# Earlier start of the attention stage: gate columns behind chunk 4, longer keep-warm series, half of the key decay on ScalarE, gate products dealt 3, 2, 3, 2, 3, 2

## What was changed

- Loads: the mask comes in two halves with a semaphore each, the tables each have their own semaphore, of the table for q only chunk 1's part is loaded, and the gate's columns are issued behind chunk 4 and no longer behind chunk 3.
- Tables: ScalarE makes the table for q of chunks 2 to 5 from that of the chunk before, by one factor per feature.
- TensorE: 36 products of ones ahead of the first scores (30 before), 40 behind them (20 before), then chunk 0's product with v, the scores of chunk 1, chunk 0's state, and 20 products of ones (before: scores of chunk 1, 20 products of ones, chunk 0).
- Key decay: heads 0 to 3 on GpSimd, heads 4 to 7 on ScalarE as four scalings of 128x64.
- Dots: the number of experts multiplied on GpSimd and summed on ScalarE is 3, 2, 3, 2, 3, 2 for the six chunks of a batch entry (3, 2, 2, 2, 2, 3 before).
- VectorE makes its two constant copies behind the mask of chunk 2 and not ahead of that of chunk 0; ScalarE copies the transposed row of chunk 23 before it sums the dots of chunk 22.

```diff
     ktab = gamma[:, None] ** -np.arange(S, dtype=np.float64)
     ktab = ktab.reshape(H, n_chunk, P).transpose(2, 1, 0)
     n_tile = B * n_chunk
+    per_chunk = np.repeat(gamma ** P, Dh).reshape(n_pair, 2 * Dh).T
     small = {
+        "per_chunk": per_chunk,
         "ident": np.eye(P),
         "before": (i[:, None] < i[None, :]).astype(float),
         "lane": np.broadcast_to(i + 1.0, (P, P)),
@@ -169,12 +171,15 @@
...
         GATE_ON_PE = (0, 1, NT - 1)
-
-
-        ld_mask = sem("ld_mask")
+        KEY_ACT = 4
+
+
+        ld_mask = [sem(f"ld_mask{i}") for i in range(2)]
+        ld_ktab = sem("ld_ktab")
         ld_const = sem("ld_const")
+        ld_rows = sem("ld_rows")
         ld_gate = sem("ld_gate")
-        ld_qtab = [sem(f"ld_qtab{c}") for c in range(NCH)]
+        ld_qtab = sem("ld_qtab")
         ld_qk = [sem(f"ld_qk{i}") for i in range(RING)]
...
 
         def pool_experts(n):
-            return 3 if n % NCH in (0, NCH - 1) else 2
+            return 3 if n % NCH in (0, 2, 4) else 2
 
         def dve_dots_upto(n):
@@ -498,23 +506,20 @@
-            def load_qtab(c):
-                e.dma_start(qtab[:, c], c_qtab.rearrange("p (c a b) -> p c a b", c=NCH, a=NPAIR)[:, c]).then_inc(ld_qtab[c], 16)
             load_qk(0)
-            e.dma_start(mask[:], c_mask.rearrange("p (a b) -> p a b", a=2)).then_inc(ld_mask, 16)
+            for half in range(2):
+                e.dma_start(mask[:, half], c_mask.rearrange("p (a b) -> p a b", a=2)[:, half]).then_inc(ld_mask[half], 16)
+            load_kv(0)
+            e.dma_start(ktab[:], c_ktab.rearrange("p (a b) -> p a b", a=NCH)).then_inc(ld_ktab, 16)
+            load_qk(1)
             e.dma_start(small[:], c_small).then_inc(ld_const, 16)
-            load_kv(0)
-            e.dma_start(ktab[:], c_ktab.rearrange("p (a b) -> p a b", a=NCH)).then_inc(ld_const, 16)
-            e.dma_start(gate_rows[:], gate).then_inc(ld_const, 16)
-            load_qk(1)
-            w.wait_ge(ld_mask, 16)
-            load_qtab(1)
+            w.wait_ge(ld_mask[1], 16)
+            e.dma_start(qtab[:, 1], c_qtab.rearrange("p (c a b) -> p c a b", c=NCH, a=NPAIR)[:, 1]).then_inc(ld_qtab, 16)
             load_kv(1)
             w.wait_ge(ld_kv[0], 16)
             load_qk(2)
-            load_qtab(2)
+            e.dma_start(gate_rows[:], gate).then_inc(ld_rows, 16)
             w.wait_ge(ld_qk[1], 16)
             load_kv(2)
             w.wait_ge(ld_kv[1], 16)
                 if n + RING - 1 < NT:
                     load_qk(n + RING - 1)
                     load_kv(n + RING - 1)
-                    if n + RING - 1 < NCH:
-                        load_qtab(n + RING - 1)
+                    if n == 1:
+                        e.dma_start(gate_cols[:].rearrange("p e d -> p (e d)"), gate_c.partition_broadcast(P)).then_inc(ld_gate, 16)
-                if n == 0:
-                    e.dma_start(gate_cols[:].rearrange("p e d -> p (e d)"), gate_c.partition_broadcast(P)).then_inc(ld_gate, 16)
...
-            def outputs(n):
+            def y_product(n):
                 c = n % NCH
...
+                if c == 0:
+                    mm.then_inc(y_ready, 1)
+
+            def with_state(n):
+                c = n % NCH
+                _, _, _, v = attention_parts(n)
+                y_bank = Y_BANKS[n % 3]
                 if c > 0:
                     w.wait_ge(decayed, decays_upto(n))
                     w.wait_ge(state_kept, 2 * states_upto(n - 1))
                     for a in range(NPAIR):
                         mm = e.matmul(psum[:, y_bank, a * P:(a + 1) * P], qdec[:, n % 2, a, :], state[:, (n - 1) % 2, a, :],
                                       start=False, stop=a == NPAIR - 1, skip_group_check=True)
-                mm.then_inc(y_ready, 1)
+                    mm.then_inc(y_ready, 1)
                 if c < NCH - 1:
                     w.wait_ge(decayed, decays_upto(n))
+                    w.wait_ge(keys_by_act, (H - KEY_ACT) * states_upto(n))
...
@@ -622,18 +633,26 @@
             def gate_product(n):
                 bank = Y_BANKS[n % 3]
                 w.wait_ge(rowT_kept, gates_upto(n))
+                w.wait_ge(ld_rows, 16)
...
-            keep_busy(30, Y_BANKS[2])
+            keep_busy(36, Y_BANKS[2])
             for n in range(NT + 3):
-                if n < NT:
-                    scores(n)
-                    if n < 2:
-                        keep_busy(20, Y_BANKS[2])
-                if 1 <= n <= NT:
-                    outputs(n - 1)
+                if n == 1:
+
+                    keep_busy(40, Y_BANKS[2])
+                    y_product(0)
+                    scores(1)
+                    with_state(0)
+                    keep_busy(20, Y_BANKS[2])
+                else:
+                    if n < NT:
+                        scores(n)
+                    if 1 <= n <= NT:
+                        y_product(n - 1)
+                        with_state(n - 1)
...
-            dots = 0
+            def next_table(c):
+
+                if c == 2:
+                    w.wait_ge(ld_qtab, 16)
+                    w.wait_ge(ld_const, 16)
+                else:
+                    w.wait_ge(qtab_made, NPAIR * (c - 2))
+                for a in range(NPAIR):
+                    e.activation(qtab[:, c, a, :], qtab[:, c - 1, a, :], ACT.Copy,
+                                 scale=per_chunk[:, a:a + 1]).then_inc(qtab_made, 1)
+
+            made_dots = [0]
+
+            def decay_keys(n):
+
+                c = n % NCH
+                k = attention_parts(n)[2].rearrange("p (h d) -> p h d", h=H)
+                w.wait_ge(ld_kv[n % RING], 16 * (n // RING + 1))
+                w.wait_ge(ld_ktab, 16)
+                if n >= 2:
+                    chunk_read(w, n - 2)
+                for h in range(KEY_ACT, H):
+                    e.activation(kdec[:, n % 2, h, :], k[:, h, :], ACT.Copy,
+                                 scale=ktab[:, c, h:h + 1]).then_inc(keys_by_act, 1)
+
+            def keep_dots(m):
+                n_dve = E - pool_experts(m)
+                for x in range(n_dve, E):
+                    i = (x - n_dve) % 2
+                    made_dots[0] += 1
+                    w.wait_ge(products, made_dots[0])
+                    e.activation(product[:, i], product[:, i], ACT.Copy, accum_out=logits[:, x, m:m + 1]).then_inc(act_dots, 1)
+
             for n in range(NT + 3):
                 if 1 <= n <= NT:
                     keep_rows(n - 1)
+                if n < NT and n % NCH < NCH - 1:
+                    decay_keys(n)
+                if 1 <= n <= NCH - 2:
+                    next_table(n + 1)
                 m = n - 3
                 if m in GATE_ON_PE:
                     w.wait_ge(gate_summed, gates_upto(m))
@@ -862,17 +917,13 @@
                         w.wait_ge(gate_summed, gates_upto(m) - 1)
                     e.copy(rowT[:, m % 2].rearrange("p k i -> p (k i)"), psum[:, Y_BANKS[m % 3], :]).then_inc(rowT_kept, 1)
                     if m == NT - 1:
-                        w.wait_ge(ld_const, 48)
+
+                        keep_dots(m - 1)
                         e.mul(minus[:], ident, -1.0).then_inc(negated, 1)
                         keep_high(0)
                         keep_high(1)
-                elif 2 <= n < NT + 2:
-                    n_dve = E - pool_experts(m)
-                    for x in range(n_dve, E):
-                        i = (x - n_dve) % 2
-                        dots += 1
-                        w.wait_ge(products, dots)
-                        e.activation(product[:, i], product[:, i], ACT.Copy, accum_out=logits[:, x, m:m + 1]).then_inc(act_dots, 1)
+                elif 0 <= m < NT - 2:
+                    keep_dots(m)
 
             def split(s, layer):
                 n = load_turn(s)
@@ -952,21 +1003,22 @@
         def vector_program(e):
             w = Waits(e)
             e.memset(ones[:], 1.0).then_inc(ones_set, 1)
-            w.wait_ge(ld_const, 48)
-            e.tensor_copy(before[:], small[:, at["before"][0]:at["before"][1]])
-            e.tensor_copy(lane[:], small[:, at["lane"][0]:at["lane"][1]]).then_inc(tabs_set, 1)
 
             dots = 0
             slot_dot = [0, 0]
             for n in range(NT + 3):
                 if n < NT:
                     w.wait_ge(scored, n + 1)
-                    w.wait_ge(ld_mask, 16)
                     if n >= 2:
                         w.wait_ge(y_ready, n - 1)
                     for half in range(2):
+                        w.wait_ge(ld_mask[half], 16)
                         e.tensor_tensor(score[:, n % 2, half, :], psum[:, S_BANK + 2 * (n % 2) + half, :], mask[:, half, :],
                                         ALU.mult).then_inc(masked, 1)
+                if n == 2:
+                    w.wait_ge(ld_const, 16)
+                    e.tensor_copy(before[:], small[:, at["before"][0]:at["before"][1]])
+                    e.tensor_copy(lane[:], small[:, at["lane"][0]:at["lane"][1]]).then_inc(tabs_set, 1)
```

(15 more changed lines are left out.)

## The program it belongs to

```python
# attention: batch 4, 8 heads, 768 steps, head width 64
state = np.zeros((B, H, D, D), dtype=np.float32)
for t in range(S):
    state = gamma[None, :, None, None] * state + np.einsum('bhd,bhe->bhde', k[:, :, t], v[:, :, t])
    y[:, :, t] = scale * np.einsum('bhd,bhde->bhe', q[:, :, t], state)
# experts: cap = N // E; pairs (token, expert) are granted from the largest logit down
logits = x @ w_gate
...
for e in range(E):
    mask = assigned == e
    h = np.maximum(x[mask] @ w1[e], 0.0)
    out[mask] = h @ w2[e]
# dense layer
h = x @ w_in
g = np.maximum(h, 0.0) + np.log1p(np.exp(-np.abs(h)))
return (g @ w_out).astype(np.float32)
```

## The kernel as it stood

| | before |
|---|---|
| median of the timed runs | 1029.14 us |
| time of the profiled execution | 1036.37 us |
| its span on the core | 1034.4 us |
| granted TensorE clock, mean | 0.986 |
| PE busy | 1008.8 us (98%) |
| DVE busy | 731.7 us (71%) |
| ACT busy | 517.1 us (50%) |
| POOL busy | 159.3 us (15%) |
| bytes moved by DMA | 102.31 MB |
| gate columns, issue to landing | 11.5 us |

### Profiler output for the unedited kernel

One profiled execution on the slowest core, in us unless ns is written; L12 is line 12 of the kernel. 1 busy time (PEld: TensorE's weight loads), 2 busy tenths in 40 slices (PEclk: granted clock), 3 DMA queues, 4 the chain that ended last, 5 costly groups with the idle time before them and its releaser, 6 DMA issues.

```text
span 1034.4 us, 17048 instructions
## 1 busy us (share of the span) xinstructions
PE 1008.8 (98%) x6145; PEld 907.0 (88%) x6145; DVE 731.7 (71%) x2509; ACT 517.1 (50%) x1052; POOL 159.3 (15%) x146
## 2 busy tenths in 40 slices
PE   8999978999999999999999999999999999999997
PEld 7999944788889889988899889988998999989996
DVE  1699968897788778877887788778877643454321
ACT  1455555635463546354635463545354545453543
POOL 2699920200020002000100010001100110011001
PEclk7999989999999999999999999999999999999999
DMA  9688733610142014301330133013401351033000
GB/s 350 223 289 283 259 106 123 216 60 1 62 137 88 1 62 123 102 1 61 122 104 1 62 106 118 1 62 95 132 1 61 96 159 31 1 108 118 1 1 31
DMA packets 30276, 102.31 MB, mean 99 GB/s; under 512 B 3952, under 2 KB 4080, under 8 KB 30064
## 3 DMA queue, kind: packets, MB, share of 16 engines
q1 hardware_dynamic: 26352, 88.63, 26.2%
q0 software_dynamic: 3840, 12.59, 3.8%
HBM read 88.62 MB, written 12.58 MB: 98 GB/s over the span
## 4 chain that ended last, share of the span: by engine, by line
PE 84%; POOL 7%; DVE 5%; issue 2%; DMA 1%; ACT 0%; SPq 0%; POOLq 0%; DVEq 0%
PE psum L732 26%; PE psum L734 25%; PE psum L733 25%; POOL product L1300 4%; PE psum L594 1%; POOL kdec L1290 1%; POOL qdec L1286 1%; PE psum L725 1%; PE psum L663 1%; PE psum L580 1%; DVE hits L1020 1%; PE psum L610 1%; DMA chunk<-qkv 1%; PE psum L601 1%; PE psum L706 0%
## 5 line engine op out<-in xcount | busy, mean ns | idle before, releaser
L1232 DVE SCALAR_TENSOR_TENSOR soft<-psum,soft 128x384 f32<-128x384 f32 x128 | 71.2, 556 | 129.0 <-ACT soft L913 128.4
L732 PE MATMUL psum<-mT_hi,kept 128*128 128x384 f32 x416 | 145.5, 350 | 0.0
L734 PE MATMUL psum<-mT_hi,kept 128*128 128x384 f32 x416 | 140.1, 337 | 0.0
L733 PE MATMUL psum<-mT_lo,kept 128*128 128x384 f32 x416 | 139.9, 336 | 0.0
L909 ACT ACTIVATE soft<-psum 128x384 f32<-128x384 f32 x128 | 63.0, 492 | 133.0 <-PE psum L734 133.0
L734 PE MATMUL psum<-kept,a_lo 128*128 128x512 f32 x312 | 123.6, 396 | 0.0
L733 PE MATMUL psum<-kept,a_hi 128*128 128x512 f32 x312 | 123.1, 395 | 0.0
L732 PE MATMUL psum<-kept,a_hi 128*128 128x512 f32 x312 | 122.0, 391 | 0.0
L1313 POOL DMA_INDIRECT rows_io<-x_rows,tok x24 | 25.2, 1050 | 573.4 <-DVE tok L1198 568.5
L919 ACT CAST a_hi<-soft 128x384 fp32r<-128x384 f32 x128 | 65.7, 513 | 92.8 <-DVE soft L1232 92.8
L732 PE MATMUL psum<-xT_hi,wa_hi 128*128 128x384 f32 x256 | 89.1, 348 | 0.4 <-DVE xT_lo L1205 0.4
(11 more groups left out here) (159 smaller groups left out, 2281.9 us busy)
## 6 DMA issues: line engine op xcount, KB each, us to landing
w_raw<-w_expert SPq DMA_DIRECT2D x64, 512.0 KB, 3.7
chunk<-qkv SPq DMA_DIRECT2D x48, 512.0 KB, 6.0
w_raw<-w_mlp SPq DMA_DIRECT2D x37, 512.0 KB, 3.5
x_rows<-row SPq DMA_DIRECT2D x24, 256.0 KB, 2.9
gate_cols<-gate_c SPq DMA_DIRECT2D x1, 2048.0 KB, 11.5
qtab<-c_qtab SPq DMA_DIRECT2D x5, 256.0 KB, 6.9
mask<-c_mask SPq DMA_DIRECT2D x1, 512.0 KB, 5.4
rows_io<-x_rows,tok POOLq DMA_INDIRECT x24, 3.6
```

The source lines that it names most:

```text
L732: e.matmul(o, lh, rh, start=start, stop=False, skip_group_check=True)
L733: e.matmul(o, lh, rl, start=False, stop=False, skip_group_check=True)
L734: return e.matmul(o, ll, rh, start=False, stop=stop, skip_group_check=True)
L1232: e.scalar_tensor_tensor(out=q, in0=psum[:, work_bank(("step", s)), 0:CAP], scalar=0.0, in1=q, op0=ALU.max, op1=ALU.add).then_inc(soft_don ...
```

## On the chip

About level: a run takes 0.5% more time than it did.

The changed kernel takes 1034.97 us (median of five, 1032.73 to 1037.03) against 1029.43 us before (1028.26 to 1030.02): ratio 1.005, 95% interval 1.0035 to 1.0066, so half a per cent slower. The profiled execution of before shown above, at 1036.37 us and a mean clock of 0.986, is of a rarer kind for that kernel: of 48 later executions of it, 40 took 1028 to 1031 us at a clock of 0.990 to 0.994, three 1032.8 to 1034.1 us at 0.989 to 0.991, and five 1036.7 to 1038.9 us at 0.985.

The account below looks back on a forecast made before the run. It placed the gain in the attention stage, the first 135 us, with VectorE limiting the rate: 8 (start) + 3 (rate) + 2 (end) = 13 us, less 1 for three full engines, giving 1017 us, range 1011 to 1023.

Parts of the forecast that it names:

- The start: TensorE from 10 to 30 us: full clock instead of 0.57, and the idle stretch before it closed, 8 us less.
- ScalarE's added work: Attention stage: four short scalings a chunk on ScalarE fit into its idle time, 23.5 us of the window.
- The rate: Chunks 2 to 22: VectorE and GpSimd, both saturated, each end 3 to 4 us sooner; counted as 3 us.
- The end: Last token tile: transposed copy (0.48 us) and gate product (1.89 us) run before the last dots, 2 us less.
- The gate columns: Loads at the start: they come later, but their 11.5 us landing should still beat the first dots.
- The way to a slower time: ScalarE's decays before its sums delay GpSimd's third product, 0.9 us in each of 19 chunks: 1038 us; slower 0.05.

## Looking back

### Why the prediction was wrong

The main cause: ScalarE runs its instructions in order, and the change put four key decays and four table scalings, 2.32 us, ahead of its copy of the logits that TensorE makes for chunks 0 and 1. The products of chunks 3 and 4 with v wait for the PSUM bank that this copy frees. With the copy alone moved ahead of them the kernel took 1028.28 us and not 1034.97. Of those 6.7 us some 4.1 are the granted clock, which fell to half behind TensorE's idle time (1035.16 us, and 1031.03 us with the idle time filled by products that nothing reads), and some 2.75 the wait itself. Five extra copies ahead of the same copy took the kernel before from 1030.03 to 1038.87 us.

The Trainium skill says in "PSUM — Partial Sum Buffer", section "Engine vs sequencer instructions", that the queues of ScalarE, VectorE and GpSimd are strictly first in, first out. The trace agrees: the gate product was done at 25.13 us, and the copy of 0.15 us ran at 27.77, behind the decays and scalings that the program puts ahead of it.

- **The start, forecast as 8 us less.** The step that failed: the forecast took the 20 us that TensorE spends at a granted clock of 0.57 ("the same work at full clock would take 11.4 us, 8.6 us less") as a cost of the timed executions. The half clock from about 12 to 28 us was in the one profiled execution of before, at 1036.37 us, and not in the usual timed ones at 1029. Run once more, the kernel before had a clock of 1.00 there and took 1028.76 us. The size was about right for the execution that it was read from: without the half clock the row of chunk 2 is stored 8.2 us sooner, at 26.57 us and not at 34.73. The warning stood in the table: the profiled execution was 7 us above the median that the forecast was subtracted from. The change with the copy moved ahead stores that row at 26.66 us, no sooner, though it stores chunk 0's 2.4 us sooner; the DMA share is 0.96 to 1.03 from 10 to 30 us in both, so the loads probably bound this start. The term was about 0 in a usual execution, not 8. What the new start may be worth is another thing: 8 of 48 executions of the kernel before took over 1032 us, and none of 30 with the new start and the wait for the copy removed or filled. No run tried the start by itself.
- **ScalarE's added work, "four short scalings a chunk, which fit into its idle time".** This step lost the forecast its sign. The 23.5 us of idle time in 60 us, on which it rests, is an average of a later stage; the question was which copy stands behind the new instructions and who waits for it. The table scalings for chunks 2 to 5, 1.26 us each time, were not counted at all. Price: 6.7 us; with the copy ahead of them the change took 1028.28 us, and the kernel before 1028.76.
- **The rate, forecast as 3 us less**, from fewer dots on VectorE and halved key decays on GpSimd. Right in kind, too large in size: half a key decay was taken as half of 1.06 us and measured 0.62, so the 20 of them save 8.7 us and not 10.6, and with the 6.5 us of added products GpSimd gains 2.2 us and not 4.1. Its period for a batch entry fell from 28.45 to about 27.55 us, and from the row of chunk 6 to that of chunk 20 the kernel before needs 66.82 us and the change with the copy ahead 64.95: 1.9 us less. The end took most of it back: chunk 22 has three products in place of two, and the routing starts at 130.41 us against 130.69.
- **The end, forecast as 2 us less.** The step that failed: that the transposed row and its gate product would run before the last dots and nothing would take their place. ScalarE sums chunk 22's dots behind the row now, so the third product waits for a slot and ends at 136.1 us, while the first two are done at 134.1. Putting the old order back, with the copy ahead, gave 1028.33 us against 1028.28: the term was about 0.
- **The gate columns**, forecast to land later but still ahead of the first dots, did so by 0.1 us: 12.0 us after 15.82, and the first dots at 27.96 us.
- **The way to a slower time** that was named, 0.9 us more per chunk from products waiting for their slots behind ScalarE's decays, did not happen; the period fell. It had the engine right and the wait wrong: the copy of the logits was held up, not the sums of the products.

### What to carry to other kernels

Compare the profiled execution's own time with the timed median before subtracting anything that its clock shows: a stretch at half clock that the timed executions lack cannot be saved in them. When work is given to an engine with idle time, look at what stands behind it in that engine's order and who waits for it; a copy of 0.15 us that frees a PSUM bank goes first. And an idle stretch of TensorE can cost twice, by its length (some 2.75 us here) and by the clock behind it (some 4.1 us).

### What the runs showed of the hardware

Idle times of much the same length were followed by half clock in some executions and not in others. In one profile of the changed kernel TensorE idled for 1.36 us up to 28.07 us, and the clock was at half level from about 29 us on. In the other it idled as long, the clock held, and it was at half level only behind the next 1.85 us:

```profile
28.27 1.97 PE L597 MATMUL psum<-chunk,score 128*128 128x64 f32 x16 [1.36 <-DVE score L1016]
```

With the copy moved ahead the clock held behind 1.27 us at 13.7 us. In the kernel before with the late copy it fell behind 0.54 and 1.23 us. What decides between them was not tried.

In the usual execution of the kernel before, the 16 score products at 5.21 us took 2.08 us and the 20 of ones behind them 2.00, where the first profile shows 1.16 and 1.29. The recorded clock is 1.00 in both, though 2.08 us is what such score products take in the first profile at half clock (at 18.26 us). The slower ones left TensorE idle for 0.64 us ahead of the next scores, and the clock held; in the first profile it was idle for 2.29 us, and the clock fell at about 11.5 us:

```profile
5.33 1.16 PE L580 MATMUL psum<-chunk 64*128 64x128 f32 x16 [0.89 <-DMA chunk<-qkv]
6.42 1.29 PE L570 MATMUL psum<-ones 128*128 128x128 bf16 x20
...
10.01 1.16 PE L580 MATMUL psum<-chunk 64*128 64x128 f32 x16 [2.29 <-DMA chunk<-qkv]
```

That this idle time decides whether the kernel loses its clock at the start is a guess from two profiles and was not tested.
